# Attention inside a chunk with the values as the stationary operand, and its exponents through one PSUM bank

**Profile.** The page is one execution under the profiler, slowest core; times in us unless marked ns, Lnnn a source line. Parts: engine busy times, 40 slices in busy tenths (PEclk is TensorE's granted clock), DMA queues, the critical chain, the costliest instruction groups (busy, mean ns, idle before and its releaser), DMA issues.

```text
span 1002.1 us, 19023 instructions
## 1 busy us (share of the span) xinstructions
PE 976.8 (97%) x7213; PEld 914.4 (91%) x7213; DVE 523.5 (52%) x1085; ACT 316.1 (32%) x645; POOL 173.4 (17%) x162
## 2 busy tenths in 40 slices
PE   6999997999999999999999999999999999999998
PEld 3688885478899999999999999999999999999997
DVE  4777775325565444544444444444454444444453
ACT  2335222022233333333333333333333333333332
POOL 4377752213004300030003001100300030000000
PEclk7899998899999999999999999999999999999999
DMA  6586766994000200010020002000200020000111
GB/s 185 177 264 198 199 213 228 381 282 139 1 1 1 74 1 0 17 59 0 0 74 0 0 0 73 0 0 0 73 0 0 0 73 0 0 0 21 40 39 60
DMA packets 23677, 71.95 MB, mean 72 GB/s; under 512 B 3600, under 2 KB 7440, under 8 KB 21584
## 3 DMA queue, kind: packets, MB, share of 16 engines
q1 hardware_dynamic: 23344, 70.94, 22.6%
q10 hardware_dynamic: 288, 0.39, 0.1%
HBM read 63.72 MB, written 3.93 MB: 68 GB/s over the span
## 4 chain that ended last, share of the span: by engine, by line
PE 95%; DVE 2%; DMA 1%; POOL 0%; issue 0%; SPq 0%; ACT 0%; DVEq 0%; POOLq 0%
PE bank L767 23%; PE bank L765 23%; PE bank L766 22%; PE bank L755 9%; PE bank L501 4%; PE bank L449 2%; PE bank L493 2%; PE bank L436 1%; PE bank L1004 1%; DMA gate<-in_gates 1%; PE bank L965 1%; PE bank L464 1%; PE bank L983 1%; PE bank L514 1%; PE bank L521 1%; PE bank L474 1%
## 5 line engine op out<-in xcount | busy, mean ns | idle before, releaser
L779 DVE SCALAR_TENSOR_TENSOR h_lo<-bank,h_hi 128x384 fp32r<-128x384 f32 x512 | 285.3, 557 | 365.6 <-ACT h_hi L774 365.4
L766 PE MATMUL bank<-w_lo,h_hi 128*128 128x320 f32 x1536 | 475.2, 309 | 0.0
L765 PE MATMUL bank<-w_hi,h_hi 128*128 128x320 f32 x1536 | 474.7, 309 | 0.0
L767 PE MATMUL bank<-w_hi,h_lo 128*128 128x320 f32 x1536 | 474.6, 309 | 0.0
L774 ACT ACTIVATE h_hi<-bank 128x384 fp32r<-128x384 f32 x512 | 251.3, 491 | 511.0 <-PE bank L755 511.0
L766 PEld LDWEIGHTS bank<-w_lo,h_hi 128*128 128x128 f32 x1536 | 289.3, 188 | 0.0
L767 PEld LDWEIGHTS bank<-w_hi,h_lo 128*128 128x128 f32 x1536 | 288.9, 188 | 0.0
L765 PEld LDWEIGHTS bank<-w_hi,h_hi 128*128 128x128 f32 x1536 | 288.3, 188 | 0.0
L755 PE MATMUL bank<-cT,a_buf 128*128 (+1 forms) x512 | 174.4, 341 | 0.0
L755 PEld LDWEIGHTS bank<-cT,a_buf 128*128 128x128 f32 x512 | 96.4, 188 | 4.0 <-issue 3.8
L1292 DVE SCALAR_TENSOR_TENSOR acc<-bank,prob,acc 128x320 f32 (+1 forms) x171 | 92.5, 542 | 2.9 <-PE bank L767 2.9
(11 more groups left out here) (175 smaller groups left out, 480.7 us busy)
## 6 DMA issues: line engine op xcount, KB each, us to landing
s_w<-in_s_w SPq DMA_DIRECT2D x8, 1280.0 KB, 11.7
raw<-in_m_w SPq DMA_DIRECT2D x8, 1280.0 KB, 6.0
nat<-in_nat SPq DMA_DIRECT2D x24, 372.0 KB, 4.4
s_w<-in_s_w SPq DMA_DIRECT2D x16, 512.0 KB, 5.6
m_w<-in_m_w SPq DMA_DIRECT2D x8, 1024.0 KB, 15.4
qk<-in_qk_t SPq DMA_DIRECT2D x48, 160.0 KB
out<-acc SPq DMA_DIRECT2D x8, 480.0 KB, 2.8
s_w<-in_s_w SPq DMA_DIRECT2D x8, 256.0 KB, 6.4
```

Of the source, the lines that this page charges most:

```text
L765: pe.matmul(dst, h_hi[j % HBUF][:, cols], w2_hi[par][:, j, :], start=j == 0, stop=False)
L766: pe.matmul(dst, h_hi[j % HBUF][:, cols], w2_lo[par][:, j, :], start=False, stop=False)
L767: last = pe.matmul(dst, h_lo[j % HBUF][:, cols], w2_hi[par][:, j, :], start=False, stop=j == FJ - 1)
L779: dve.scalar_tensor_tensor(h_lo[j % HBUF][:, :], bank[6 + j % 2][:, 0:TB], 0.0, h_hi[j % HBUF][:, :].bitcast(F32), ALU.max, ALU.subtract). ...
```

**Old kernel.**

- time, median of 3 runs (lowest to highest): 1003.09 us (1001.54 to 1003.66)
- profiled execution: its time, its span: 1003.79 us, 1002.1 us
- PE busy over the span: 976.8 us, 97%
- DVE / ACT / POOL busy over the span: 523.5 / 316.1 / 173.4 us
- chain that ended last: PE / DVE / DMA: 95% / 2% / 1%

**Reference program.**

```python
for t in range(S):
    m_new = np.maximum(f_gate[:, :, t] + m, i_gate[:, :, t])
    f_stab = np.exp(f_gate[:, :, t] + m - m_new)
    i_stab = np.exp(i_gate[:, :, t] - m_new)
    C = f_stab * C + i_stab * np.einsum('bhd,bhe->bhde', vt, kt)
    n = f_stab * n + i_stab * kt
    y[:, :, t] = o * einsum(C, qt) / np.maximum(np.abs(n . qt), 1.0)
...
d = exp(x @ phi) ...; x = mixture of 8 experts over 32 slots
...
for e in range(E):
    out += P[:, e:e + 1] * (np.maximum(x @ w1[e], 0.0) @ w2[e])
```

**Patch.**

`within` now keeps 64 columns of the group's array, of which the last 41 are a head's values and ones, as the weights, and moves the 128x128 decayed scores past them; the two heads of a pair write the two halves of the partitions of bank 1, so the result has positions along the free axis. ScalarE copies the bank to `vT`, and TensorE turns it back with four transposes into bank 4 (`turn_back`), where `sums` reads it as before. Bank 1 was one of the two banks of `spread`: both halves of the exponents now go through bank 0, one after the other, and `spread` works over all 128 rows with `a_one`, a copy in which ScalarE has set the rows of the other batches to zero (`pick_batch`).

```diff
+    vT = put("vT", [P, PAIRS, T], F32)
+    batch_mask = put("batch_mask", [P, B], F32)
+    a_one = [put(f"a_one{i}", [P, T], F32R) for i in range(2)]
...
-    ps_cum = [shaped(bank[a], PAIRS * T, "s (n t) -> s n t", t=T) for a in range(2)]
+    ps_cum = shaped(bank[0], PAIRS * T, "s (n t) -> s n t", t=T)
+    ps_vT = shaped(bank[1], PAIRS * T, "e (n t) -> e n t", t=T)
-    ps_intra = bank[4][:, 2 * D1:2 * D1 + H * D1].rearrange("t (h e) -> t h e", e=D1)
+    ps_intra = bank[4][:, :].rearrange("t (h e) -> t h e", e=LOW)[:, :, LOW - D1:LOW]
...
-                sp.wait_ge(sem("sums_ready"), i + 1)
+                sp.wait_ge(sem("within_done"), i + 1)
...
-                act.activation(decay[i % 2][:, a, :, :], ps_cum[a], ACT.Exp).then_inc(sem("exp_ready"), 1)
+                act.activation(decay[i % 2][:, a, :, :], ps_cum, ACT.Exp).then_inc(sem("exp_ready"), 1)
+        def pick_batch(i):
+            b, c = place(i)
+            if b == 0:
+                act.wait_ge(sem("rows_split"), 2 * over_phases(c) + 2)
+            if i == 0:
+                act.wait_ge(sem("batch_masked"), 1)
+            if i >= 2:
+                act.wait_ge(sem("cum_spread"), 2 * (i - 1))
+            act.activation(a_one[i % 2][:, :], a_rows[:, c * T:(c + 1) * T].bitcast(F32), ACT.Copy, scale=batch_mask[:, b:b + 1])\
+               .then_inc(sem("batch_picked"), 1)
+        def copy_vT(i):
+            act.wait_ge(sem("within_done"), i + 1)
+            if i >= 1:
+                act.wait_ge(sem("sums_ready"), i)
+            act.activation(vT[:, :, :], ps_vT, ACT.Copy).then_inc(sem("vT_ready"), 1)
...
+        pick_batch(0)
+        pick_batch(1)
         exps(0)
+        pick_batch(2)
         exps(1)
         for i in range(NG):
             if i >= 3:
                 copy_xT(i - 3)
             if i + 2 < NG:
                 exps(i + 2)
+            if i + 3 < NG:
+                pick_batch(i + 3)
+            copy_vT(i)
...
-        def spread(i):
...
-            for a in range(2):
-                if i >= 1:
-                    pe.wait_ge(sem("exp_ready"), 2 * (i - 1) + a + 1)
-                pe.matmul(ps_cum[a], a_rows[rows, c * T:(c + 1) * T], cum_of[c % 2][rows, a * PAIRS:(a + 1) * PAIRS, :],
-                          start=True, stop=True).then_inc(sem("cum_spread"), 1)
+        def spread(i, a):
+            c = i // B
+            pe.wait_ge(sem("batch_picked"), i + 1)
...
+            if i or a:
+                pe.wait_ge(sem("exp_ready"), 2 * i + a)
+            pe.matmul(ps_cum, a_one[i % 2][:, :], cum_of[c % 2][:, a * PAIRS:(a + 1) * PAIRS, :],
+                      start=True, stop=True).then_inc(sem("cum_spread"), 1)
...
-            for h in reversed(range(H)):
-                v1 = PAIRS * KW + (h + 1) * D1
-                last = pe.matmul(bank[4][:, h * D1:(h + 3) * D1], wts[i % 2][:, h % 2, h // 2, :],
-                                 nt[i % SLOTS][:, v1 - 3 * D1:v1], start=True, stop=True)
+            if i >= 1:
+                pe.wait_ge(sem("vT_ready"), i)
+            for n in range(PAIRS):
+                for a in range(2):
+                    end = PAIRS * KW + (2 * n + a + 1) * D1
+                    last = pe.matmul(ps_vT[LOW * a:LOW * a + LOW, n, :], nt[i % SLOTS][:, end - LOW:end], wts[i % 2][:, a, n, :],
+                                     start=True, stop=True)
+            last.then_inc(sem("within_done"), 1)
+        def turn_back(i):
+            pe.wait_ge(sem("vT_ready"), i + 1)
+            for n in range(PAIRS):
+                last = pe.transpose(bank[4][:, n * P:(n + 1) * P], vT[:, n, :], ident[:, :])
             last.then_inc(sem("sums_ready"), 1)
...
         for i in range(NG):
             if i + 2 < NG:
-                spread(i + 2)
+                spread(i + 2, 0)
             if i + 1 < NG:
                 scores(i + 1)
+            if i + 2 < NG:
+                spread(i + 2, 1)
...
             if i >= 2:
                 turn_x(i - 2)
+            turn_back(i)
...
-                    dve.wait_ge(sem("sums_ready"), i - 1)
+                    dve.wait_ge(sem("within_done"), i - 1)
```

More of the change, by code:

```diff
@@ L421, in attention_pe @@
     def attention_pe(pe):
-        def spread(i):
[L425 to L428, removed]
+        def spread(i, a):
+            c = i // B
+            pe.wait_ge(sem("batch_picked"), i + 1)
+            if i == 0:
                 pe.wait_ge(sem("cum_placed0"), 1)
-            elif b == 0:
-                pe.wait_ge(sem("rows_split"), 2 * over_phases(c) + 2)
+            elif i % B == 0:
                 pe.wait_ge(sem("cum_placed"), c)
-            for a in range(2):
-                if i >= 1:
-                    pe.wait_ge(sem("exp_ready"), 2 * (i - 1) + a + 1)
-                pe.matmul(ps_cum[a], a_rows[rows, c * T:(c + 1) * T], cum_of[c % 2][rows, a * PAIRS:(a + 1) * PAIRS, :],
-                          start=True, stop=True).then_inc(sem("cum_spread"), 1)
+            if i or a:
+                pe.wait_ge(sem("exp_ready"), 2 * i + a)
+            pe.matmul(ps_cum, a_one[i % 2][:, :], cum_of[c % 2][:, a * PAIRS:(a + 1) * PAIRS, :],
+                      start=True, stop=True).then_inc(sem("cum_spread"), 1)
         def scores(i):
@@ L525, in attention_pe @@
         pe.wait_ge(sem("ident_ready"), 1)
-        spread(0)
+        spread(0, 0)
         scores(0)
-        spread(1)
+        spread(0, 1)
+        for a in range(2):
+            spread(1, a)
         for i in range(NG):
             if i + 2 < NG:
-                spread(i + 2)
+                spread(i + 2, 0)
             if i + 1 < NG:
                 scores(i + 1)
+            if i + 2 < NG:
+                spread(i + 2, 1)
             if i >= 6 and i % B == 2:
@@ L572, in attention_dve @@
         dve.tensor_reduce(head_mask[:, :], ident[:, :].rearrange("p (j n a) -> p a n j", n=PAIRS, a=2), AX.X, ALU.add).then_inc(sem("head_masked"), 1)
+        dve.tensor_reduce(batch_mask[:, :], ident[:, :].rearrange("p (b j) -> p b j", b=B), AX.X, ALU.add).then_inc(sem("batch_masked"), 1)
         dve.wait_ge(sem("kinds"), 1)
```

**Forecast.** TensorE, busy without a break, bounds attention (30 to 158 us). Products, turn back and exponents give -3 to +2 us over 24 steps; last four steps wait about 0.4 us each, first step and tail add 1-2 us: 1003.5 us, 995 to 1012.

**Outcome.** Run time went up by 1.7%.

The changed kernel takes 1019.03 us, median of 4 runs (1017.75 to 1020.34), beside 1002.69 us before: ratio 1.0171, 95% interval 1.0155 to 1.0188. It is slower by 16.3 us, above the range.

The account below looks back on a forecast made before the run.

Parts of the forecast that it names:

- The new products and the turn back take about 0.1 us less a step: Attention step on TensorE: products fall from 1.82 to 1.0-1.1 us, four added transposes cost 0.64 us, net about -0.1 us.
- The exponents keep their cost, up to 0.2 us more over 128 rows: Attention step on TensorE: exponent matmuls keep 512 columns and 0.66 us, up to 0.2 us more over 128 rows.
- ScalarE has room, and its copy fits behind the share for the state (the forecast's "state products") and the transposes of x: Attention step: ScalarE's added 512-element copy, 0.59 us, must fit behind state products and x transposes, 0.92 us.
- the forecast's 0.4 us: Last four attention steps, where the state products are missing: about 0.4 us of waiting each.
- The strongest way to the slower side: Attention, one exponent bank: second exponent matmul awaits first exp, which waits for GpSimd; 0.5 us a step gives 1013 us.

**Why the prediction was wrong.**

The forecast was 1003.5 us, 995 to 1012; the time was 1019.03 us. The main cause: ScalarE runs a sigmoid over the output gate, with two table loads, three times during the attention, and the changed kernel lets TensorE stand still behind it. Without these passes the changed kernel took 1004.98 us, 14.1 us less; without them the kernel before took 1002.46 us in place of 1002.54 us, no less that can be measured. Both are balances: without the passes TensorE waits for another once-only piece of work, VectorE's third split of the gates, which costs one step of the changed kernel 3.7 us and one of the kernel before 2.5 us.

- *The new products and the turn back take about 0.1 us less a step.* Right in direction, too cautious: products 0.92 us in place of 1.82 us, where 1.0 to 1.1 us was forecast, and turn back 0.41 us where 0.64 us was. A plain step fell from 5.54 to 5.13 us, by 0.4 us. The forecast had taken the time of the score products (1.09 us), which are paired on row halves, for pairs on column halves; these were even a little faster.
- *The exponents keep their cost, up to 0.2 us more over 128 rows.* About right: the two exponent matmuls take 0.41 and 0.31 us from start to next start, 0.72 us in place of 0.66 us.
- *ScalarE has room, and its copy fits behind the share for the state (the forecast's "state products") and the transposes of x.* This is the step that failed. In a plain step the copy did fit. In the last four, without a share, the turn back waited 0.2 us (three of them) and not the forecast's 0.4 us, for which its own rows (a copy of 0.59 us behind 0.48 us of transposes) give 0.1 us. But the room was judged by how much ScalarE has to do in a step, a copy of 0.59 us and a scaling, and not by how long it can be away at once. It is away for 6.4 us at a stretch (91.86 to 98.30 us: load 1.28, sigmoid 3.40, the copy of x, load 1.28). In the kernel before TensorE issued both exponent matmuls two groups ahead and into two banks, had 10.4 us of matmuls in hand when ScalarE turned to this sigmoid, and did not wait; now the second exponent matmul needs an exp about 1.7 us after the start of the first, and the turn back needs a copy at the end of each step.
- *The strongest way to the slower side: the second exponent matmul waits for an exp, 0.5 us in every step, because of GpSimd; 1013 us.* The place of the wait was right and its cause was not. In the undisturbed steps it hardly waited; the whole price fell into two steps, 4.38 and 5.17 us of waiting behind a sigmoid.
- *Not in the sum: the clock.* Behind the longer wait TensorE was granted 0.50 for 6 us, and rows took about twice as long; behind the other it was 0.59 over 7.2 us. The two steps grew by 6.8 and 8.2 us, 15.0 us, of which the waits themselves are 9.5 us.

What each part does: with two exponent banks put back, and the new products kept (their result went through the bank of the sums), the kernel took 1009.78 us, 9.2 us less; the rest of the waiting behind a sigmoid then comes from the copy for the turn back and the copies behind it (waits of 1.60 and 2.93 us). The one bank alone in the kernel before cost 17.2 us (1019.78 us), and without sigmoids 8 us (1011.22 us): there its steps are 0.18 us longer, and TensorE meets a long piece of VectorE's work instead. So the prices of the parts do not add up to that of the whole. In the change the shorter products pay for the longer exponents and for new waits around the logits (0.5 to 0.8 us, because ScalarE's copy of the logits comes behind its copy of the products); even without the sigmoids the change gains nothing, and its attention ends at 172.75 us where that of the kernel before ends at 172.02 us. That the table loads and not the sigmoid's own time make the wait was not separated. How much of the loss would go with the sigmoid elsewhere in ScalarE's queue was not tried.

The Trainium skill, "ScalarE: Activation LUTs", section "Table sets: the hidden batching unit", advises to batch calls by table set. In the trace each sigmoid between exps brings two loads. The same page of the Trainium skill, section "What ACT_TABLE_LOAD costs", gives about 1.28 us for a load, and the trace agrees, with 1.28 us each. It adds 1.38 us of drain to a switch; here the sigmoid starts 1.30 us after the load does (91.86 to 93.16 us), so the trace shows no such drain.

**What to carry to other kernels.**

Before one engine is made to depend on another inside a step, list the longest stretch that the other is away for once-only work, and compare it with the matmuls that the first has in hand; a mean busy share hides it. A second PSUM bank between two engines is that reserve: giving it away costs little in the plain steps (0.18 us each where it was done alone) and most of its price in the odd ones (13.7 us in two). When such a wait is long, price the rows behind it at the lower clock too. And when a long piece of work is taken out of one engine, look at what the others then do at the same time.

**What was not expected of the hardware.**

The slower clock followed a short wait too: with one exponent bank and no sigmoids TensorE waited 1.21 us, and its granted clock over the next 6.7 us was 0.52; the windows of that kernel around the wait's end:

```profile
52.45:55.60 3.15, 2.02 (x19) 1.33 (x18) 3.11 (x6) 1.62 (x4) 1.85 (x3) 0.95 0.68 186
55.68:62.41 6.73, 6.73 (x43) 6.23 (x44) 4.44 (x11) 0.00 (x0) 2.44 (x4) 0.52 0.96 364
```

TensorE was busy throughout those 6.7 us, was back at 1.00 in the next step, and the step cost 4.4 us more, over three times the wait. The length of the wait alone does not decide it. In the kernel before without its sigmoids a wait of 0.89 us was followed by 0.68 over 5.4 us. In the changed kernel with two exponent banks, a wait of 1.60 us that ended at 50.38 us was not followed by a slower clock; its window from 50 to 75 us:

```profile
50.00:75.00 25.00, 22.33 (x299) 18.62 (x301) 19.33 (x44) 11.53 (x30) 20.76 (x25) 1.00 0.92 285
```

What made the difference stays open. In the changed kernel waits of 0.5 to 0.8 us left no slower step behind them: the step after the one at 151.69 us (wait 0.76 us) takes 5.64 us (152.40 to 158.04 us) with a wait of 0.63 us in it.
